# Hash attention with routed experts: hash bits from one product in step 6, and the first pair's mask rows written by engines

## The edit

GpSimd adds the high and the low part of q and k of the next pair, a quarter at a time, as each low part is ready. The hash bits come from one product with this sum instead of two that add up in PSUM, and it stands in step 6 instead of step 4; VectorE makes the mask rows in step 7 instead of step 6. For pair 0, ScalarE and VectorE write the mask rows of both heads in place, with a column that holds 1 for the rows of a head, and no mask rows are moved by DMA; seven warm-up products in front of its scores become two.

```diff
 # gpsimd
+            def whole_rows(i):
+                gp.wait_ge(s.bits_ps, i)
+                for u in range(UNITS):
+                    x, cols = u // 2, slice(u % 2 * HALF, (u % 2 + 1) * HALF)
+                    gp.wait_ge(s.low_ready, i * UNITS + u + 1)
+                    gp.tensor_tensor(whole[:, x, cols], split[:, HIGH[x], cols].bitcast(fp32),
+                                     split[:, LOW[x], cols].bitcast(fp32), ALU.add).then_inc(s.whole_ready, 1)
+            for i in range(1, PAIRS):
+                whole_rows(i)
 # tensor
+            def whole_bits(i):
+                pe.wait_ge(s.whole_ready, i * UNITS)
+                for x in range(2):
+                    for half in range(2):
+                        rows = 64 * x + 32 * half
+                        last = pe.matmul(prep_ps[rows:rows + 32, 0:HALF], proj_w[:],
+                                         whole[:, x, half * HALF:(half + 1) * HALF], start=True, stop=True)
+                last.then_inc(s.bits_ps, 1)
...
-                    if nxt and t == UNITS:
-                        prep_unit(i + 1, UNITS, 1 - par, tails)
-                        prep_unit(i + 1, UNITS + 1, 1 - par, tails)
+                    if nxt and t == UNITS + 2:
+                        whole_bits(i + 1)
...
-            warm_up(score_ps[0][:, 0, :], 7)
+            warm_up(score_ps[0][:, 0, :], 2)
 # vector
-                    if nxt and t == UNITS + 2:
+                    if nxt and t == UNITS + 3:
                         masks(i + 1)
...
+                for h in range(2):
+                    ve.tensor_reduce(head_rows[:, h:h + 1], heads[:, :, h, :], AX.XY, ALU.add)\
+                        .then_inc(s.vchain, 1)
...
+            def first_q_masks(h):
+                for half in range(2):
+                    r = 32 * half
+                    ve.tensor_scalar(hi_mask[0][D:D + 4 * BITS, 1, h, half * HALF:(half + 1) * HALF],
+                                     bits01[r:r + 4 * BITS, :], head_rows[r:r + 4 * BITS, h:h + 1], None,
+                                     ALU.mult).then_inc((s.first_h0, s.first_h1)[h], 1)
...
-            masks(0, warm=False)
+            bits(0)
             ve.wait_ge(s.rows_zeroed, 1)
-            for half in range(2):
-                ve.tensor_copy(hi_mask[0][D:D + 2 * BITS, 1, 0, half * HALF:(half + 1) * HALF],
-                               bits01[32 * half:32 * half + 2 * BITS, :]).then_inc(s.first_h0, 1)
+            for h in range(2):
+                first_q_masks(h)
 # scalar
-            for half in range(2):
-                r = 64 + 32 * half
-                act.activation(hi_mask[0][D:D + 4 * BITS, 0, 0, half * HALF:(half + 1) * HALF],
-                               bits01[r:r + 4 * BITS, :], ACT.Copy, scale=BIG).then_inc(s.first_h0, 1)
+            for h in range(2):
+                for half in range(2):
+                    r = 64 + 32 * half
+                    act.activation(hi_mask[0][D:D + 4 * BITS, 0, h, half * HALF:(half + 1) * HALF],
+                                   bits01[r:r + 4 * BITS, :], ACT.Copy, scale=BIG)\
+                        .then_inc((s.first_h0, s.first_h1)[h], 1)
 # sync
             move_parts(0, 1)
-            sp.wait_ge(s.rows_zeroed, 1)
-            sp.wait_ge(s.masks_done, 1)
-            for dst, src in k_mask_moves(0, slice(1, 2)) + q_mask_moves(0, 1):
-                sp.dma_start(dst, src).then_inc(s.first_masks, 16)
             load_v(0, 0)
             load_qk(2, 0)
```

More of the change, by code:

```diff
@@ L54, in build_program @@
     MASKS0, MASKS1 = 4 * 16, 2 * 16
-    FIRST = 7
+    FIRST0, FIRST1 = 7, 4
     NT = N // P
@@ L143, in build_program @@
         v_in = sb("v_in", [P, 2, 2, J, D], fp32, att)
+        whole = sb("whole", [P, 2, S], fp32, att)
         proj_in = sb("proj_in", [P, 2 * BITS], fp32, att)
         bit_off = sb("bit_off", [P, 5], fp32, att)
+        head_rows = sb("head_rows", [P, 2], fp32, att)
         mask_scale = sb("mask_scale", [P, 1], fp32, att)
@@ L189, in build_program @@
         names = """rows_zeroed const_g const_v const_d zeroed q_even q_odd k_even k_odd proj_loaded v_loaded
-            prep_T high_ready low_ready bits_ps bits_sbuf masks_done first_h0 first_masks parts_h0 parts_h1 masks_h0
+            prep_T high_ready low_ready bits_ps bits_sbuf whole_ready masks_done first_h0 first_h1 parts_h0 parts_h1 masks_h0
             masks_h1 scores_ready max_done bias_ready
@@ L222, in part_moves, with k_mask_moves @@
                      (hi_mask[par][0:D, :, h], split[own, 1:3]))]
-        def k_mask_moves(par, heads):
-            n = heads.stop - heads.start
-            return [(hi_mask[par][D:D + 4 * BITS, 0, heads, half * HALF:(half + 1) * HALF].bitcast(fp32),
+        def k_mask_moves(par):
+            return [(hi_mask[par][D:D + 4 * BITS, 0, :, half * HALF:(half + 1) * HALF].bitcast(fp32),
                      mask_rows[64 + 32 * half:64 + 32 * half + 4 * BITS, None, :].bitcast(fp32)
-                     .broadcast_to([4 * BITS, n, HALF])) for half in range(2)]
+                     .broadcast_to([4 * BITS, 2, HALF])) for half in range(2)]
         def q_mask_moves(par, h):
@@ L269, in move_masks @@
             def move_masks(par):
-                for dst, src in k_mask_moves(par, slice(0, 2)) + q_mask_moves(par, 0):
+                for dst, src in k_mask_moves(par) + q_mask_moves(par, 0):
                     sp.dma_start(dst, src).then_inc(s.masks_h0, 16)
@@ L279, in prepare @@
                 move_parts(par, 1)
-                sp.wait_ge(s.masks_done, i + 1)
+                sp.wait_ge(s.masks_done, i)
                 move_masks(par)
@@ L314, in _ @@
             sp.wait_ge(s.rows_zeroed, 2)
-            sp.wait_ge(s.masks_done, 2)
+            sp.wait_ge(s.masks_done, 1)
             move_masks(1)
@@ L458, in prep_high @@
                     if isinstance(i, int) and i == 1:
-                        act.wait_ge(s.first_h0, FIRST)
+                        act.wait_ge(s.first_h0, FIRST0)
                     else:
@@ L618, in bit_offsets @@
                 ve.tensor_reduce(bit_off[:, 4:5], bit_off[:, 0:4], AX.X, ALU.add).then_inc(s.vchain, 1)
-                ve.wait_ge(s.vchain, 5)
+                heads = ident[:].rearrange("p (n c) -> p n c", n=4)[:, :, 0:4 * BITS]\
+                    .rearrange("p n (h b) -> p n h b", h=2)
+                for h in range(2):
+                    ve.tensor_reduce(head_rows[:, h:h + 1], heads[:, :, h, :], AX.XY, ALU.add)\
+                        .then_inc(s.vchain, 1)
+                ve.wait_ge(s.vchain, 7)
             def prep_low(i, u, bank_ps):
@@ L627, in prep_low, with bits @@
                                         ALU.subtract).then_inc(s.low_ready, 1)
-            def masks(i, warm=True):
+            def bits(i):
                 ve.wait_ge(s.bits_ps, i + 1)
-                if isinstance(i, int) and i == 1:
-                    ve.wait_ge(s.first_h0, FIRST)
                 ve.tensor_scalar(bits01[:], prep_ps[:, 0:HALF], 0.0, bit_off[:, 4:5], ALU.is_gt,
@@ L636, in masks @@
                 ve.wait_ge(s.bits_sbuf, i + 1)
+            def masks(i):
                 if isinstance(i, int) and i == 1:
[L638 to L641, removed]
+                    ve.wait_ge(s.first_h0, FIRST0)
+                    ve.wait_ge(s.first_h1, FIRST1)
+                bits(i)
+                ve.wait_ge(s.masks_h0, i * MASKS0 - MASKS0)
+                ve.wait_ge(s.masks_h1, i * MASKS1 - MASKS1)
                 ve.tensor_scalar(mask_rows[:], bits01[:], mask_scale[:, 0:1], None,
                                  ALU.mult).then_inc(s.masks_done, 1)
+            def first_q_masks(h):
[4 more added lines that the diff above has]
+                                     ALU.mult).then_inc((s.first_h0, s.first_h1)[h], 1)
             def maximum(i, t):
@@ L696, in w1_low @@
                                      ALU.subtract).then_inc(s.w1_lo_ready, 1)
-            chained = [5]
+            chained = [7]
             def chain(ins):
@@ L898, in prep_unit @@
                         pe.wait_ge(s.tail_read, i * 2 - 4)
-                elif u <= UNITS:
+                else:
                     pe.wait_ge(s.low_ready, i * UNITS + u)
[L901 to L904, removed]
+                transpose_unit(u, par, prep_ps)
             def scores(i, t, par, warm):
@@ L910, in scores @@
                 if first and t == 0:
-                    pe.wait_ge(s.first_h0, FIRST)
+                    pe.wait_ge(s.first_h0, FIRST0)
                 elif t == 0:
@@ L917, in scores @@
                     if first:
-                        pe.wait_ge(s.first_masks, 4 * 16)
+                        pe.wait_ge(s.first_h1, FIRST1)
                     else:
```

## What the kernel has to compute

```python
# attention: batch 2, 8 heads, 768 tokens, head size 64, 6 hash bits
q_bits = (einsum('bhsd,dk->bhsk', q, proj) > 0)
k_bits = (einsum('bhsd,dk->bhsk', k, proj) > 0)
mask = bucket(q_bits)[:, :, :, None] == bucket(k_bits)[:, :, None, :]
scores = where(mask, (q @ k.T) / sqrt(64), -1e9)
x = softmax(scores) @ v                  # 1536 tokens of 512
# mixture of 8 experts, top 1, at most 384 tokens each
y = relu(x @ w1[e]) @ w2[e]              # 512 -> 1024 -> 512
out[token] = gate[token] * y             # zero for tokens past the capacity
```

## Baseline

| what | before |
|---|---|
| median of 3 runs (range) | 486.87 us (485.81 to 486.98) |
| the profiled execution, its time and its span | 487.02 us, 485.3 us |
| TensorE (PE) matmul busy | 458.8 us, 95% |
| VectorE (DVE) busy | 337.0 us, 69% |
| ScalarE (ACT) busy | 263.6 us, 54% |
| GpSimd (POOL) busy | 40.3 us, 8% |
| granted TensorE clock, mean | 0.989 of full speed |
| chain that ended last: PE, DVE, DMA | 85%, 5%, 3% |

### One profiled run, no edit

The page is one execution under the profiler, slowest core; times in us unless marked ns, Lnnn a source line. Parts: engine busy times, 40 slices in busy tenths (PEclk is TensorE's granted clock), DMA queues, the critical chain, the costliest instruction groups (busy, mean ns, idle before and its releaser), DMA issues.

```text
span 485.3 us, 8775 instructions
## 1 busy us (share of the span) xinstructions
PE 458.8 (95%) x2988; PEld 353.1 (73%) x2989; DVE 337.0 (69%) x702; ACT 263.6 (54%) x553; POOL 40.3 (8%) x53
## 2 busy tenths in 40 slices
PE   5989999999999999999999679999999999999994
PEld 2566676676676776767676339898989898989893
DVE  4587777777777777787786547676767686858541
ACT  3476666566566576566565406464646463737330
POOL 7000000000000000000130230010101101010101
PEclk9999999999999999999999889999999999999998
DMA  7787377656875699537444144839392929384300
GB/s 137 174 169 164 65 155 229 145 135 187 186 218 119 155 317 232 180 62 157 160 155 150 56 173 164 287 136 319 107 348 85 358 87 337 113 318 128 121 1 29
DMA packets 58796, 82.74 MB, mean 170 GB/s; under 512 B 29399, under 2 KB 32527, under 8 KB 58768
## 3 DMA queue, kind: packets, MB, share of 16 engines
q1 hardware_dynamic: 54672, 75.67, 54.6%
q0 software_dynamic: 2240, 6.31, 3.4%
q10 hardware_dynamic: 1856, 0.40, 0.4%
HBM read 47.24 MB, written 16.81 MB: 132 GB/s over the span
## 4 chain that ended last, share of the span: by engine, by line
PE 85%; DVE 5%; DMA 3%; ACT 2%; issue 2%; SPq 1%; POOL 1%; ACTq 0%; POOLq 0%; DVEq 0%
PE score_ps L1077 19%; PE score_ps L1092 18%; PE pv_ps L953 14%; PE score_ps L925 13%; PE pT_ps L938 13%; PE prep_ps L884 2%; PE prep_ps L874 2%; ACT probs L473 2%; PE prep_ps L970 1%; PE pT_ps L1062 1%; PE prep_ps L971 1%; DVE one_negmax L649 1%; SPq L301 1%; DMA proj_in<-in_proj 1%; DMA slots<-dispatch 1%
## 5 line engine op out<-in xcount | busy, mean ns | idle before, releaser
L649 DVE TENSOR_REDUCE one_negmax<-score_ps 128x1 f32<-128x768 f32 x96 | 91.4, 952 | 21.6 <-PE score_ps L925 21.2
L473 ACT ACTIVATE probs<-score_ps,exp_coef 128x768 f32<-128x768 f32 x96 | 95.4, 994 | 8.9 <-DVE exp_coef L652 8.4
L485 ACT ACTIVATE probsT<-pT_ps 128x384 f32<-128x384 f32 x96 | 47.3, 493 | 82.4 <-PE pT_ps L938 82.2
L938 PEld LDWEIGHTS pT_ps<-ident,probs 128*128 128x128 f32 x576 | 64.5, 140 | 33.4 <-issue 24.4
L938 PE MATMUL pT_ps<-ident,probs 128*128 128x128 f32 x576 | 81.2, 277 | 3.4 <-DVE probsT L662 3.1
L953 PE MATMUL pv_ps<-probsT,v_in 128*64 128x384 f32 x384 | 72.5, 499 | 0.7 <-ACT xT_half L493 0.7
L662 DVE COPY probsT<-pT_ps 128x384 f32<-128x384 f32 x96 | 53.2, 554 | 26.3 <-PE pT_ps L938 26.2
L925 PE MATMUL score_ps<-hi_mask 128*128 128x384 f32 x192 | 57.8, 382 | 2.7 <-ACT probs L473 1.8
L566 ACT ACTIVATE w_hi<-w_raw 128x512 fp32r<-128x512 f32 x64 | 40.0, 625 | 35.1 <-PE score_ps L1092 35.1
L1092 PE MATMUL score_ps<-w_hi,h_hi 128*128 128x512 f32 x128 | 51.0, 399 | 0.0
L1092 PE MATMUL score_ps<-w_hi,h_lo 128*128 128x512 f32 x128 | 50.5, 394 | 0.0
(11 more groups left out here) (125 smaller groups left out, 593.8 us busy)
## 6 DMA issues: line engine op xcount, KB each, us to landing
w_raw<-in_moe_w SPq DMA_DIRECT2D x16, 2048.0 KB, 8.4
lo_hi<-split SPq DMA_DIRECT2D x30, 384.0 KB, 5.8
dispatch<-zero_row SPq DMA_DIRECT2D x6, 1028.0 KB, 6.0
hi_mask<-split SPq DMA_DIRECT2D x15, 384.0 KB, 6.8
slots<-dispatch SPq DMA_DIRECT2D x8, 514.0 KB, 3.7
q_in<-in_q SPq DMA_DIRECT2D x32, 96.0 KB, 2.9
v_in<-in_v SPq DMA_DIRECT2D x8, 384.0 KB, 3.3
out_moe<-zero_row SPq DMA_DIRECT2D x6, 512.0 KB, 6.4
```

Of the source, the lines that this page charges most:

```text
L473: act.activation(probs[:, t % NP, :].rearrange("p (a c) -> p a c", a=2), score_ps[t % 2][:, :, 0:HALF], ACT.Exp, bias=exp_coef[:, t, 1:2], ...
L485: act.activation(probsT[:, j // JH, h, JH:J, (j % JH) * P:(j % JH + 1) * P], pT_ps[1][:, 0:HALF].rearrange("p (a c) -> p a c", a=JH), ACT. ...
L649: ve.tensor_reduce(one_negmax[:, t, 1:2], score_ps[t % 2][:, :, 0:HALF], AX.XY, ALU.max, negate=True).then_inc(s.max_done, 1)
L938: last = pe.transpose(pT_ps[bank_n][:, a * P:(a + 1) * P], probs[:, t % NP, kt * P:(kt + 1) * P], ident[:])
```

## A guess before measuring

TensorE, busy for 95% of the span, was taken to set the pace in the steady pairs. 486.9 - 5.2 + 1.0 - 2.0 = 480.7, stated as 481.0 us with some allowance; range 478.4 to 483.8 us.

## On the chip

Run time went down by 0.7%.

The changed kernel takes 484.32 us (median of 20 runs, 482.77 to 485.37), the kernel before 487.18 us (median of 20 runs, 485.81 to 491.25): by the medians 2.9 us faster, where 5.9 were forecast. The ratio, by the means of the runs, is 0.993, with a 95% interval of 0.9914 to 0.9946, which is 3.4 us. The forecast range ended at 483.8 us: the new median lies just above it, and 0.993 times the 486.87 us from which the forecast started is 483.5 us, just inside it. The profiled executions differ by about as much: 482.2 us of span (484.08 us its own time) against 485.3 (487.02).

What follows compares the result with a forecast made beforehand.

Steps and rivals of the forecast that it cites:

- The hash product: Step 4 of each pair: 8 instructions instead of 16 save about 0.75 us, seven times over, 5.2 us.
- an exponential that the old product covered: Step 4, before the scores of step 5: TensorE would be ready before it ends; 0.15 us a pair, 1.0 us in all.
- the filled wait of 0.20 us: Step 6: the shorter product fills idle time of similar size; no gain was counted.
- The sums and the later mask rows: Steps 4 and 5 hide the four GpSimd sums, and the later mask rows cost nothing.
- VectorE and GpSimd getting in each other's way: Whole kernel: some allowance, with which the sum of 480.7 us was stated as 481.0.
- The start: Before head 1's first scores in pair 0: engines write mask rows within about 2 us of the bits; gain 2.0 us.
- the move of their parts: Start: the move of head 1's parts comes last, landing at about 18.1 us.
- The five dropped warm-ups: Start, before pair 0's scores: dropping them gives nothing beyond the 2.0 us.
- Pair 6: Counted like the other pairs: 0.75 us less hash product, 0.15 us charged for the exponential.

## Looking back

### Why the prediction was right in direction and half off in size

The main cause of the gain is the halved hash product in the steady pairs: pairs 1 to 5 (of the 8 pairs of heads, counted from 0) became 31.41 - 30.84 = 0.57 us shorter each, 2.83 us in all, of 2.9 us measured. With both products put into step 6 and no sums, the same pairs took 31.48 us, and the kernel 1.0008 times the time of before (0.9985 to 1.0031): moved but not halved, the product brings nothing. What is missing from the forecast lies at two places: up to the start of pair 1 (0.99 us gained where 2.6 were counted), where TensorE's granted clock fell to half behind an idle stretch, and in pair 6 (0.50 us lost where 0.6 of gain were counted), where TensorE waited for VectorE.

- **The hash product.** Forecast: 0.75 us less on TensorE, less 0.15 us for an exponential that the old product covered, 0.6 us for each of seven pairs. Measured: step 4 shorter by 1.11 us (1.43 us of product gone, 0.24 us of waiting for the exponential new), step 6 longer by 0.52 us (0.78 us of product, with a wait of 0.20 us filled by it). That is 0.59 us, as forecast, in the pairs that have no routing on VectorE. The close agreement is partly luck: the product shrank by 0.65 us and not 0.75, the new wait is 0.24 us and not 0.15, and the filled wait of 0.20 us, which the forecast named but did not count, makes up for both.
- **The sums and the later mask rows.** Forecast: hidden. For TensorE's product they were: a sum took 1.0 us, the fourth was done by 117.49 us in pair 3 while its product began at 121.33, and none of the pairs behind the first began by waiting for mask rows. In pair 6 one was not hidden: it held up a routing instruction of VectorE, and step 3 took 4.16 us with sums and 3.85 to 3.86 without. The forecast had added 0.3 us for VectorE and GpSimd getting in each other's way; the size is right, but it was read from no row.
- **The start, forecast at 2.0 us: the step that failed.** The reasoning took the time of head 1's first scores as the gain. That they would wait for the move of their parts was right (18.59 us; 18.1 was forecast, so 1.49 us of gain instead of 2.0). But with the mask rows early and five warm-ups gone, TensorE stood idle for 2.68 us in front of them, and in the profiled execution its granted clock was 0.52 and 0.63 from 20 to 24 us. By step 3 pair 0 was 0.11 us later than before. The five dropped warm-ups did not give nothing, as was forecast: they took the work away that had kept TensorE busy. With three of them put into the gap, the clock was 1.00 throughout the start, and pair 1 began 1.53 us sooner, 2.52 us before the old kernel's. Pair 0 in all, with its own hash product, brought 0.99 us where 2.0 + 0.6 had been counted, so the clock is nearly all of what it lacked. Where the clock falls differs between executions: with the start alone changed, it fell earlier, at 10 to 14 us, and pair 1 began 1.40 us earlier than before. So the gap's cost is shown for the profiled execution, not its average.
- **Pair 6, forecast like the others: this failed too.** It became 0.50 us longer, 0.3 us of it by the sum just named; the rest is mainly steps 4 to 6, which took 8.20 us where 8.05 were taken before and a gain of 0.6 was counted. The old product in step 4 had covered 1.7 us of routing that VectorE does in front of step 5's maximum in this pair. With the product gone, the scores came earlier than VectorE was free, the transposes waited 0.88 us for it, and the new product stood behind them. With this routing moved to step 8, steps 4 to 6 took 7.14 us instead of 8.20 and the pair 1.01 us less; the kernel took 0.9907 times the time of before (0.9875 to 0.9939), where 0.81 us of the profiled difference belong to an earlier fall of the clock in pair 0. The forecast had multiplied by seven what it had read from one pair.

Added up, 0.99 + 2.83 - 0.50 = 3.32 us at the last pair, where 2.6 + 3.0 + 0.6 = 6.2 had been forecast.

### What to carry to other kernels

Work taken off the engine that sets the pace is worth its time only in those stages where that engine sets the pace: look at each stage that differs from the loop (first, last, with extra work on another engine) on its own, instead of multiplying one reading. A product that is on the critical path can also be the cover for another engine's work; ask what becomes bare when it goes. And warm-up products are judged by the idle time that they fill up to the next real work, not by whether that work waits for them.

### What the runs showed of the hardware that had not been expected

**VectorE with two SBUF inputs stands behind a GpSimd sum.** Timeline of pair 6, changed kernel, GpSimd and VectorE:

```profile
203.86 1.01 POOL L406 TENSOR_TENSOR whole<-split 128x384 f32<-128x384 f32 x1 [2.38 <-DVE split L641]
...
204.43 0.49 DVE L740 TENSOR_TENSOR shifted<-logit,neg_top 128x24 f32<-128x24 f32 x1
```

The same instruction without sums (two products in step 6):

```profile
207.90 0.18 DVE L728 TENSOR_TENSOR shifted<-logit,neg_top 128x24 f32<-128x24 f32 x1
```

It took 0.49 instead of 0.18 us, and ended at 204.92, 0.05 us after the sum. The small instruction behind each maximum (L677, 0.16 us alone) took 0.20 to 0.27 us when a sum was running as it began, and ended 0.01 to 0.02 us after the sum, each time. The maxima themselves, with their input in PSUM, took 0.95 us either way. The Trainium skill, "SBUF — State Buffer", section "Who interferes with whom", says that a VectorE instruction with two SBUF inputs contends with a GpSimd instruction that reads SBUF, and one with at most one SBUF input, outside the two-port modes, does not; this trace agrees, with 0.49 against 0.18 us, and with the maxima's 0.95 us. Here it cost up to 0.1 us an instruction, and 0.3 us once, because the sums were nearly done when these instructions came. The 0.1 us did not show in the steady pairs (steps 0 to 3 of pair 2 took 10.31 us with sums and 10.30 without); the 0.3 us did lengthen step 3 of pair 6.

**The half clock can come once more where the experts begin.** Windows of the kernel with the gap filled, and of the changed kernel:

```profile
288.00:292.00 4.00, 4.00 (x27) 4.00 (x27) 1.79 (x4) 1.08 (x3) 0.00 (x0) 0.70 0.85 336
```

```profile
288.00:292.00 4.00, 3.34 (x28) 3.34 (x29) 3.00 (x5) 2.24 (x6) 0.00 (x0) 1.00 1.00 395
```

With the gap filled, the first expert's input was ready 1.3 us earlier (286.2 against 287.5 us) and the last one's at the same 447.1 us: the clock of 0.70 took the lead back. With two products in step 6 the clock was 0.57 from 292 to 296 us; in the profiles of the kernel before, of the changed one and of the one with the routing moved there was no such second fall. That such falls are what spreads the runs of one kernel over 3 us is likely, but not shown: in the 20 runs of the kernel before that were timed beside the experiments, the longer ones have the lower mean granted clock (correlation -0.67), which does not say in which stage.
